# Attention and two expert layers on one core: the mean taken from constant columns, GpSimd's blend held until the negated maxima are ready, and the general path in eight passes

### What is the reference?

```python
def _attn_ref(q, k, v, proj):                       # 2 x 8 heads, 768 x 64
    ...
    mask = q_bucket[:, :, :, None] == k_bucket[:, :, None, :]
    scores = scale * np.matmul(q, k.transpose(0, 1, 3, 2))
    scores = np.where(mask, scores, -1000000000.0)
    scores = scores - np.max(scores, axis=-1, keepdims=True)
    attn = np.exp(scores)
    attn = attn / (np.sum(attn, axis=-1, keepdims=True) + 1e-09)
    return np.matmul(attn, v).astype(np.float32)

def _moe_ref(x, w_gate, w1, w2, capacity):          # 1536 x 512, 8 experts, capacity 384
    ...
    h = np.maximum(np.einsum('ecd,edf->ecf', disp, w1), 0.0)
    y = np.einsum('ecf,efd->ecd', h, w2)
    ...

def _moe2_ref(x, w_in, w_out):                      # 512 -> 2048 -> 512
    h = x @ w_in
    relu6 = np.clip(h + 3.0, 0.0, 6.0)
    g = h * relu6 / 6.0
    return (g @ w_out).astype(np.float32)
```

### What does the change do?

It has four parts. (1) The products of v_sum and mean_w (`turn_mean`) are gone: the probability tiles have two more columns that hold 1/768 (low part: what rounding leaves), and the second half of each value product is taken over 258 columns instead of 256, so that the mean stands in the column behind the outputs; ScalarE spreads that column when it copies it. GpSimd sums v for the last head alone. (2) GpSimd waits in each head for the negated maxima before it blends. (3) Behind the last head, GpSimd's blend of the head before waits for VectorE's last probability split, and the last chunk of the first expert's weights goes from GpSimd to VectorE, behind the slots. (4) The general path takes 8 passes of 256 slots instead of 16 of 128.

```diff
@@ -42,6 +42,8 @@
     MR = 96
     KM = 96
     KS = 98
+    SU = S + 2
+    SP = S + 8
 
     ST = (capacity + P - 1) // P
...
     MS = 224
-    MORE = 2
+    MORE = 2 * P
     ROWS = [P, MS - P]
     WC = DC * F + FC * DM
...
 
-        mean_T_ps = out_pair[0:D, 2 * BANK - P:2 * BANK]
+        mean_T_ps = out_pair[0:D + 1, S:S + 1]
         last_mean_ps = prep_ps[0:D, 0:P]
         last_back_ps = prep_ps[:, BANK:BANK + XW]
...
-            def sum_v(h, first=False, second=False):
-
-                pool.wait_ge(v_in[h.side], h.turn * 16 + 16)
-                if not first:
-                    pool.wait_ge(v_summed, h.i)
-                if not first and not second:
-                    pool.wait_ge(turned_back, h.i - 1)
-                g.tensor_tensor(v_three[:, :, :], v_raw[:, h.side, 0:3, :], v_raw[:, h.side, 3:6, :],
+            def sum_last_v():
+
+                pool.wait_ge(v_in[LAST.side], LAST.turn * 16 + 16)
+                g.tensor_tensor(v_three[:, :, :], v_raw[:, LAST.side, 0:3, :], v_raw[:, LAST.side, 3:6, :],
                                 ALU.add).then_inc(v_step, 1)
-                pool.wait_ge(v_step, h.i * 2 + 1)
+                pool.wait_ge(v_step, 1)
                 g.tensor_tensor(v_two[:, :], v_three[:, 0, :], v_three[:, 1, :], ALU.add).then_inc(v_step, 1)
-                pool.wait_ge(v_step, h.i * 2 + 2)
-                g.tensor_tensor(v_sum[:, h.side, :], v_two[:, :], v_three[:, 2, :], ALU.add).then_inc(v_summed, 1)
+                pool.wait_ge(v_step, 2)
+                g.tensor_tensor(v_sum[:, :], v_two[:, :], v_three[:, 2, :], ALU.add).then_inc(v_summed, 1)
...
             def head(h, first=False, second=False, last=False, spare=None):
@@ -688,8 +685,10 @@
                         low_probs(h.prev(), kc)
                 low_v(h)
                 if not first and not second:
+                    pool.wait_ge(negmax_ready, h.i + 1)
                     blend_mean(h.prev().prev())
-                sum_v(h, first, second)
+                if last:
+                    sum_last_v()
 
             head(first, first=True)
             head(first.next(), second=True)
@@ -698,7 +697,7 @@
                 head(Head(turn, 1), spare=lambda: first_low(turn - 1))
                 head(Head(turn + 1, 0))
             head(LAST, last=True, spare=lambda: first_low(CHUNKS - 2))
-            first_low(CHUNKS - 1)
+            pool.wait_ge(lo_done_v, LAST.i * BY_V + C)
             blend_mean(LAST.prev())
             pool.wait_ge(mean_kept, 1)
             pool.wait_ge(f_step, HEADS)
@@ -733,13 +732,14 @@
             flag = crowded_flag(pool, ENGINE.Pool)
             with pool.If_ne(flag, 0):
                 pool.wait_ge(s_hot, 1)
-                for n in range(MORE * E):
-                    if n:
-                        pool.wait_ge(more_turned, n)
-                    e, st = n // MORE, MT - 1 + n % MORE
-                    g.indirect_dma_start(out=rows_in[:, 0:DM], out_offset=None, in_=x_all,
-                                         in_offset=bass.IndirectOffsetOnAxis(ap=token_i[:, e, st:st + 1], axis=0),
-                                         bounds_check=N - 1, oob_is_err=False).then_inc(more_rows, 16)
+                pool.wait_ge(y_copied, E * DC + 2)
+                for e in range(E):
+                    if e:
+                        pool.wait_ge(more_turned, e)
+                    for t in range(2):
+                        g.indirect_dma_start(out=more_rows_in[t], out_offset=None, in_=x_all,
+                                             in_offset=bass.IndirectOffsetOnAxis(ap=token_i[:, e, MT - 1 + t:MT + t], axis=0),
+                                             bounds_check=N - 1, oob_is_err=False).then_inc(more_rows, 16)
...
             def copy_out(h):
-                act.wait_ge(mean_turned, h.i + 1)
+                act.wait_ge(pv_done, h.i + 1)
                 a.activation(out_T[:, :], out_pair[0:D + 1, 0:S], ACT.Copy)
-                a.activation(mean_T[:, :], mean_T_ps, ACT.Copy).then_inc(out_copied, 1)
+                a.activation(mean_T[:, :], mean_T_ps.to_broadcast([D + 1, P]), ACT.Copy).then_inc(out_copied, 1)
...
             v.tensor_scalar(v_hi[:, :, :, D], zeros[:, 0:2 * C].rearrange("p (a c) -> p a c", a=2), 1.0, None, ALU.add)
+            step(v.tensor_scalar(probs_hi[:, :, S:SU], zeros[:, 0:2 * C].rearrange("p (c n) -> p c n", n=2), 1.0 / S, None, ALU.add))
+            step(v.tensor_scalar(probs_lo[:, :, S:SU], probs_hi[:, :, S:SU].bitcast(F32), -1.0, 1.0 / S, ALU.mult, ALU.add))
...
@@ -1189,6 +1191,9 @@
             tables(1)
             hot_rows(1)
             slots()
+            dve.wait_ge(whi_done, CHUNKS)
+            v.tensor_tensor(w_lo[0][:, (CHUNKS - 1) * CC:], w_raw[0][:, (CHUNKS - 1) * CC:],
+                            w_hi[0][:, (CHUNKS - 1) * CC:].bitcast(F32), ALU.subtract).then_inc(first_lo, 1)
...
@@ -1348,6 +1352,7 @@
             pe.wait_ge(setup, setup_first[0])
 
             halves = ((0, BANK), (BANK, S))
+            halves_u = ((0, BANK), (BANK, SU))
 
...
                     pe.wait_ge(v_lo_done, h.i + 1)
                     pe.wait_ge(out_read, h.i + 2)
-                for lo, hi in halves:
+                for lo, hi in halves_u:
                     v_h, v_l = v_hi[:, h.side, kc, :], v_lo[:, h.side, kc, :]
                     mm(out_pair[0:D + 1, lo:hi], v_h, probs_hi[:, kc, lo:hi], start=(kc == 0), stop=False)
                     mm(out_pair[0:D, lo:hi], v_l, probs_hi[:, kc, lo:hi], start=False, stop=False)
                     ins = mm(out_pair[0:D + 1, lo:hi], v_h, probs_lo[:, kc, lo:hi], start=False, stop=(kc == C - 1))
                 if kc == C - 1:
+                    if counted is not None:
+                        ins = count(counted)
                     ins.then_inc(pv_done, 1)
 
             def last_mean():
-                pe.wait_ge(v_summed, HEADS)
+                pe.wait_ge(v_summed, 1)
                 pe.wait_ge(exp_done, HEADS * C)
-                mm(last_mean_ps, v_sum[:, LAST.side, :], mean_w[:, :], start=True, stop=True).then_inc(mean_early, 1)
+                mm(last_mean_ps, v_sum[:, :], mean_w[:, :], start=True, stop=True).then_inc(mean_early, 1)
 
             def turn_last_mean():
                 pe.wait_ge(mean_copied, 1)
-                mm(last_back_ps, mean_T[:, :], back[0:D, LAST.i, 0:XW], start=True, stop=True).then_inc(mean_back, 1)
-
-            def turn_mean(h):
-
-                pe.wait_ge(v_summed, h.i + 1)
-                mm(mean_T_ps, v_sum[:, h.side, :], mean_w[:, :], start=True, stop=True).then_inc(mean_turned, 1)
+                mm(last_back_ps, mean_T[0:D, :], back[0:D, LAST.i, 0:XW], start=True, stop=True).then_inc(mean_back, 1)
...
                 if not last:
-                    ins = mm(out_ps[0][:, MEAN:MEAN + XW], mean_T[:, :], back[0:D, h.i, 0:XW], start=True, stop=True)
+                    ins = mm(out_ps[0][:, MEAN:MEAN + XW], mean_T[:, :], back[:, h.i, 0:XW], start=True, stop=True)
...
@@ -1500,10 +1503,6 @@
                 max_tile(h, 5, first)
                 values(4)
                 values(5)
-                if counted is not None:
-                    count(counted)
-                if not first:
-                    turn_mean(h.prev())
                 cross(h, 0, last)
                 turn_max(h, first, last)
                 cross(h, 1, last)
```

More of the change, by code:

```diff
@@ L81, in hashed_attention_moe_kernel @@
     SORT_AT = 2
-    LAST_EXTRA = float(YC - P)
-    assert ST == MT + 1 and (MT - 1) * P < MS <= MT * P and N + P <= YC and GTT == DC and NG >= 2
+    LAST_EXTRA = float(YC - MORE)
+    assert ST == MT + 1 and (MT - 1) * P < MS < MT * P and DC * MORE == 2 * BANK and N + P <= YC and GTT == DC and NG >= 2
     q_v = q.rearrange("b h (p c) d -> (b h) p (c d)", p=P)
@@ L118, in hashed_attention_moe_kernel @@
         first_i = at("first_i", [P, E], I32)
-        extra_i = at("extra_i", [P, MORE, E], I32)
-        more_gate = at("more_gate", [P, E], F32)
+        extra_i = at("extra_i", [P, E], I32)
         kept = at("kept", [P, 4 + E], F32)
@@ L124, in hashed_attention_moe_kernel @@
         first_f = at("first_f", [P, E], F32)
-        extra_f = at("extra_f", [P, MORE, E], F32)
+        extra_f = at("extra_f", [P, E], F32)
+        beyond = at("beyond", [P, 1], F32)
+        more_gate = at("more_gate", [P, E], F32)
         onehot = at("onehot", [P, B, C + 4, E], F32)
@@ L144, in hashed_attention_moe_kernel @@
         hidden_at = top[0]
-        h_hi = at("h_hi", [P, max(FC * MS, HR * GT)], F32R)
-        h_lo = at("h_lo", [P, max(FC * MS, HR * GT)], F32R)
+        h_hi = at("h_hi", [P, max(FC * MORE, HR * GT)], F32R)
+        h_lo = at("h_lo", [P, max(FC * MORE, HR * GT)], F32R)
         hidden_end = top[0]
@@ L153, in hashed_attention_moe_kernel @@
         gate_T = gate_b[0:SL, 0:P]
+        more_rows_in = [rows_in[:, 0:DM], gate_b[:, 0:DM]]
         groups_end = top[0]
@@ L182, in hashed_attention_moe_kernel @@
         top[0] = shared
```

(96 more changed lines are left out.)

7 lines of the change are left out of this document (2 added, 5 removed).

### Where does the old version spend its time?

The page is one execution under the profiler, slowest core; times in us unless marked ns, Lnnn a source line. Parts: engine busy times, 40 slices in busy tenths (PEclk is TensorE's granted clock), DMA queues, the critical chain, the costliest instruction groups (busy, mean ns, idle before and its releaser), DMA issues.

```text
span 790.7 us, 12093 instructions
## 1 busy us (share of the span) xinstructions
PE 747.1 (94%) x4490; PEld 628.1 (79%) x4490; DVE 454.4 (57%) x767; ACT 345.0 (44%) x529; POOL 234.9 (30%) x228
## 2 busy tenths in 40 slices
PE   4899999999999997699999999979999999999996
PEld 3677777777777765599999999968888888888885
DVE  5677777877888778476666667833343223222221
ACT  2454556565654554155544444523343223232222
POOL 4257676566767673431100100000000200010001
PEclk9999999999999999599999999989999999999999
DMA  5764444444454301765567745430000100010001
GB/s 120 200 185 105 106 98 110 118 120 98 108 118 99 94 10 25 261 217 178 194 216 239 239 177 182 176 109 1 0 1 1 53 1 1 0 54 1 0 1 53
DMA packets 67484, 80.36 MB, mean 102 GB/s; under 512 B 41660, under 2 KB 44756, under 8 KB 66932
## 3 DMA queue, kind: packets, MB, share of 16 engines
q1 hardware_dynamic: 62420, 69.33, 30.3%
q0 software_dynamic: 2240, 7.34, 3.0%
q10 hardware_dynamic: 2784, 3.18, 1.1%
HBM read 56.53 MB, written 9.45 MB: 83 GB/s over the span
## 4 chain that ended last, share of the span: by engine, by line
PE 86%; DVE 5%; ACT 4%; issue 3%; DMA 1%; POOL 1%; SPq 0%; POOLq 0%; DVEq 0%; ACTq 0%
PE score_ps L1568 11%; PE score_ps L1570 11%; PE score_ps L1569 11%; PE out_pair L1568 7%; PE out_pair L1570 7%; PE out_pair L1569 7%; PE score_ps L1382 4%; PE out_pair L1435 4%; PE out_pair L1437 4%; PE out_pair L1436 4%; PE out_pair L1459 3%; ACT probs L773 3%; PE score_ps L1411 3%; PE prep_ps L1368 2%; PE score_ps L1419 2%
## 5 line engine op out<-in xcount | busy, mean ns | idle before, releaser
L680 POOL TENSOR_TENSOR probs_lo<-probs,probs_hi 128x768 fp32r<-128x768 f32 x60 | 109.4, 1859 | 89.8 <-ACT probs_hi L777 89.8
L1323 DVE SCALAR_TENSOR_TENSOR y_all<-y_all,out_pair 128x512 f32<-128x512 f32 x48 | 33.0, 688 | 138.4 <-ACT y_all L908 138.4
L1201 DVE TENSOR_TENSOR w_lo<-w_raw,w_hi 128x1024 fp32r<-128x1024 f32 x72 | 87.7, 1221 | 26.0 <-ACT w_hi L787 26.0
L747 POOL DMA_INDIRECT out<-y_all,target_i x12 | 11.9, 988 | 295.3 <-ACT y_all L923 293.4
L995 DVE TENSOR_REDUCE rowmax<-score_ps 128x1 f32<-128x768 f32 x96 | 88.7, 952 | 14.7 <-PE score_ps L1382 14.3
L908 ACT ACTIVATE y_all<-out_pair,three 128x512 f32<-128x512 f32 x48 | 33.0, 688 | 139.2 <-PE out_pair L1570 139.2
L787 ACT ACTIVATE w_hi<-w_raw 128x1024 fp32r<-128x1024 f32 (+1 forms) x80 | 81.6, 1053 | 6.3 <-issue 6.3
L1568 PE MATMUL score_ps<-w_hi,h_hi 128*128 128x512 f32 x192 | 76.0, 396 | 5.8 <-DVE h_lo L1330 5.8
L1568 PE MATMUL out_pair<-yT_hi,w_hi 128*128 128x512 f32 x192 | 74.8, 390 | 1.3 <-issue 1.3
L1569 PE MATMUL score_ps<-w_lo,h_hi 128*128 128x512 f32 x192 | 75.4, 393 | 0.0
L1570 PE MATMUL score_ps<-w_hi,h_lo 128*128 128x512 f32 x192 | 75.4, 393 | 0.0
(11 more groups left out here) (226 smaller groups left out, 1744.5 us busy)
## 6 DMA issues: line engine op xcount, KB each, us to landing
w_raw<-in_moe_w SPq DMA_DIRECT2D x32, 1024.0 KB, 7.4
w_raw<-in_moe_w_in SPq DMA_DIRECT2D x4, 1024.0 KB, 5.8
w_raw<-in_moe_w_out SPq DMA_DIRECT2D x4, 1024.0 KB, 7.3
qk_raw<-in_q SPq DMA_DIRECT2D x16, 192.0 KB, 3.7
qk_raw<-in_k SPq DMA_DIRECT2D x16, 192.0 KB, 3.8
v_raw<-in_v SPq DMA_DIRECT2D x16, 192.0 KB, 2.4
k_pair<-q_ext SPq DMA_DIRECT2D x16, 192.0 KB, 3.0
k_pair<-qk_lo SPq DMA_DIRECT2D x16, 192.0 KB, 3.3
```

What stands on the lines that cost most here:

```text
L680: g.tensor_tensor(probs_lo[:, kc, :], probs[:, kc, :], probs_hi[:, kc, :].bitcast(F32), ALU.subtract).then_inc(lo_done_p, 1)
L1201: return v.tensor_tensor(w_lo[side][:, cols], w_raw[side][:, cols], w_hi[side][:, cols].bitcast(F32), ALU.subtract)
```

### How fast was the old version?

| | us |
|---|---|
| median of 3 runs | 792.89 (790.8 to 793.52) |
| the profiled execution's own time | 792.46 |
| its span | 790.7 |
| TensorE matmul busy | 747.1 (94%) |
| VectorE busy | 454.4 (57%) |
| ScalarE busy | 345.0 (44%) |
| GpSimd busy | 234.9 (30%) |
| mean granted TensorE clock | 0.981 of full |

### What was predicted before the run?

In attention, what TensorE issues and its few waits were taken to count. 5.4 - 0.3 + 1.8 + 1.9 = 8.8 us less gave 784.0 us, range 779.5 to 788.5.

### What happened to the run time?

New time over old: 0.9881, so faster.

| | before | after |
|---|---|---|
| median, us | 793.2 (790.8 to 793.77) | 783.24 (782.76 to 783.98) |
| ratio | | 0.9881, 95% interval 0.9859 to 0.9903 |
| the profiled execution's own time, its span | 792.46, 790.7 | 783.98, 782.2 |
| TensorE matmul busy | 747.1 | 740.6 |
| GpSimd busy | 234.9 | 218.6 |

What follows compares the result with a forecast made beforehand.

Steps and rivals of the forecast that it cites:

- The mean's product leaves the chain: Attention heads: 0.36 us of TensorE's chain goes in 15 heads, 5.4 us; two more columns cost 0.3 us in all.
- Behind the last head, 1.9 us: VectorE's splits, 1.55 and 1.47 us beside GpSimd, fall to 0.96 and 0.55 once chunk and blend move: 1.9 us.
- The held blend gives 1.8 us: With the blend held, negated maxima are ready before TensorE asks: about 0.15 us in 12 heads, 1.8 us.
- still ahead of the turned-back output that VectorE divides next: In each head the held blend ends some 0.6 us later, yet before the output that VectorE divides.
- the prediction's slower case: Held blend meets VectorE's division and first splits: about 1 us more in 12 heads, some 796 us; chance of slower 0.05.
- The general path isn't entered, so it changes nothing: General path, its code now shorter: not entered with these inputs; no term for it in the sum.
- the stall at 514 to 520 us: Where ScalarE passes the general path; might move either way, taken as unchanged.

### Why was the prediction right, and why for half of it by luck?

The forecast was 784.0 us and the kernel took 783.24. The direction and the size were right, but of the four parts of the change two were judged rightly in size and two wrongly, by about the same amount in opposite directions: one gave 4.7 us less than predicted, the other 4.1 us more. That their errors cancel is luck.

- **The mean's product leaves the chain, 5.4 us less 0.3 for wider products: right in size.** With the constant columns alone the kernel took 787.26 us beside 792.63, 5.4 us less, and each of 12 heads was 0.33 us shorter. Two more columns in 18 products cost nothing that can be seen. The picture of a TensorE with hardly a gap no longer held, though: with the product of 0.36 us gone, TensorE stood 0.49 us in each of 12 heads for the negated maxima, and the head's length was set by VectorE's way to them.
- **Behind the last head, 1.9 us: right.** With this part alone the kernel took 791.41 us beside 793.36, and the last head's stretch was 1.8 us shorter. VectorE's splits there fell from 1.55 and 1.47 us to 0.96 and 0.55 once GpSimd didn't work beside them.
- **The held blend gives 1.8 us: wrong in sign.** GpSimd's blend was made to wait for the negated maxima, so that VectorE negates them undisturbed. This costs 2 to 3 us: without the hold the kernel took 781.36 us against 783.24, and 12 heads took 210.4 us against 213.4. The half of the step that was reasoned out held, and was priced too low: the negation fell from 0.8 to 0.17 us, and TensorE's wait for it, 0.49 us a head once the mean's product was gone, went away.

  The step that failed is "still ahead of the turned-back output that VectorE divides next". I compared the blend's end with that output, and left out that VectorE, before it divides, waits until the blend has read `alone`, its mark of the rows without a match, and then writes it anew: it waited 32.0 us in all against 12.5 before. The blend also came later than said, about 1.2 us, counted from the copy of the head's output, and not 0.6, where the division had 1.15 us of room.

  In a head without a chunk of weights this just fits, and the head takes 17.1 us. In a head with one, `alone` meets the chunk, which GpSimd starts right behind the blend now that the sums of v are gone (2.34 us for an operation of 0.17), the division starts late, and TensorE waits for VectorE's splits (0.2 and 0.3 us in two such heads): about 17.7 us. In the two heads with routing work, that work stands between `alone` and the division, and a split slides into GpSimd's own (2.54 us for one of 0.96) and TensorE waits 1.6 and 1.8 us: 19.5 and 19.7 us instead of 17.5. These two heads lost 4.2 us; the other ten gained 1.3.

  With the write of `alone` moved behind the splits of the next head, the 12 heads took 206.0 us, 17.1 in all but the last, and the kernel 776.34 us. That is the mechanism of the prediction's slower case; it was priced at about 12 us and took 7.4 in the 12 heads; against it stand the 4.4 us by which the 206.0 lie under the 210.4 without the hold, so that 3.0 are left as its net cost.
- **The general path isn't entered, so it changes nothing: wrong.** Its shortening from 16 to 8 passes is worth 4.1 us, the second largest part of the gain: with the shorter path alone the kernel took 788.53 us beside 792.63. The prediction named the stall at 514 to 520 us and took it as unchanged, at nothing, without a reason. ScalarE stood 6.35 us behind its branch past 16 passes of its own instructions, and 0.38 us past 8. With only ScalarE's list halved its gap went to 0.39 us as well, so that it comes from its own list is shown; VectorE, with its long list, then showed a gap of 5.67 us, and the kernel took 792.21 us, hardly less than before. That the gain needs both lists is thus likely, but wasn't run. The Trainium skill, in "Advanced Engine Details and Errata" under "ISA Cache", says that an engine's instruction cache has only two lines, of 256 instructions each. A gap that comes with the longer list and goes with the shorter one fits that, but no run here shows what the engine does in the gap or where the limit lies.

The main cause of the 10 us is thus two things: the mean's product off TensorE's chain (5.4 us) and the shorter lists to branch past (4.1 us). The part behind the last head adds 2.0 us and the hold takes 2.9 back, which makes 8.6 of the 9.4 us that the ratio stands for; each of these is uncertain by about 2 us, so the sum is a plausible one and no proof.

One stretch misled in both traces. In the first head the score pairs fell from 0.64 to 0.35 us at about 30.7 us into the kernel before, and only behind 32.7 us into the one after; the granted clock was 1.00 in both. This moves the first copies by up to 2 us, and it comes and goes between kernels that are equal there (42.96 to 45.04 us for the first copy in those with the old heads), so none of it is put down to the change.

### What carries over to other kernels?

When work on one engine is held back to spare another, follow everything that waits for it, buffers to be overwritten too, and ask whether the spared engine itself stands in that line; if so, move the waiting operation before judging the hold. When an operation leaves a full engine, ask what it had covered: here 0.36 us of TensorE's work went and a wait of 0.49 us came to light. Compare the order in which two engines will meet, not only the pair that met before: an operation of 0.17 us that lands beside a long one of GpSimd can cost as much as that one. Code that is never entered isn't free if it lies between two busy stretches: look behind every branch for a gap that waits for nothing, on each engine, and shorten the list on all of them, since one engine's gap can hide another's.

### What did the runs show of the hardware?

- Some VectorE operations that start beside a GpSimd instruction end only about when it ends: `alone`, a tensor-scalar operation of 128x6 in SBUF, took 0.17 us by itself and 2.34 us beside a chunk of 2.38 us. Others keep their length: in the kernel before, beside a chunk, the division's first operation, of the same size but read from PSUM, took 0.17 us, and the reciprocal of 128x6 behind it, from SBUF to SBUF, 0.19 us. The Trainium skill, in "GPSIMD Engine Reference" under "Specifications", says that the SBUF interfaces are shared with VectorE, with contention for instructions in a two-port mode or with two SBUF inputs; the rows agree in that not all operations are slowed, and add that a tiny one pays the length of the other's.
- Branching past a list of 16 passes left ScalarE without work for 5.8 to 6.5 us in three kernels, past 8 passes for 0.38 or 0.39 us in five. Half the list takes away over nine tenths of the gap.
- TensorE's granted clock fell to 0.50 (1.2 GHz) behind such a stall. Stretches of the kernel before (us, then busy time of TensorE, its weight loads, VectorE, ScalarE and GpSimd, granted clock, DMA share, GB/s):

```profile
519.20:521.20 2.00, 0.44 (x2) 0.01 (x1) 0.00 (x0) 1.01 (x2) 0.00 (x0) 1.00 0.70 266
521.20:523.20 2.00, 0.00 (x0) 0.00 (x0) 1.82 (x2) 0.69 (x3) 0.00 (x0) 0.70 0.07 25
523.20:525.20 2.00, 0.65 (x2) 0.56 (x3) 1.29 (x2) 1.22 (x3) 0.00 (x0) 0.50 0.03 8
```

  TensorE had stood still for 4.9 us; the clock was back at 1.00 (2.4 GHz) from 529.2 us on. In this dip eight products took 0.43 us each instead of 0.23, 1.6 us more. The kernel after dips as well, to 0.57 at 513 to 515 us, after a pause of 2.2 us, and so does the one with the shorter path alone, to 0.50 at 521 to 523 us, after a pause of 2.09 us. So the pause costs more than its own length, and the shorter path shortens the pause without saving the dip.
